# Attention products one batch later, one transfer for both heads' q and k, sink columns copied on chip, and gate logits in 32 matmuls

## What was changed

In attention, each product batch and the sinks' product come one batch later: `pv(p-1, 0)` stands at tile 1 of the next pair, `pv(p-1, 1)` at tile 3, `pv(p-1, 2)` and the sinks' product at tile 5. `turn_sinks` moves from tile 2 to tile 1, and `round_x` and `rest_x` of a pair move from tile 4 to tile 0 of the pair after the next. q and k of both heads come in three transfers for eight, with no transfer for the sinks' columns: GpSimd (for the first pair VectorE) copies them inside `k_sb`, which gets four more columns. v of a pair is loaded ahead of the `w_in` and `w_out` segments. The gate weights are laid twice, so that 32 matmuls give the logits.

```diff
+        def sink_columns(p):
+            k_p = k_sb[:, p % 2, :, :]
+            ends = [k_p[:, :, at:at + NS] for at in (0, PW)]
+            return ends, k_p[:, 0:1, NS:2 * NS].to_broadcast([P, QT - 1, NS])
+        def both_heads(a):
+            return a.rearrange("h r n -> (h r) n")[DH:3 * DH]
...
-            def load_qk(p, h):
...
+            def load_qk(p):
+                k_p = both_heads(kT[p])
+                sp.dma_start(q_sb[:, p % 2, :], both_heads(qT[p])).then_inc(qk_loaded[p % 2], 16)
+                sp.dma_start(k_sb[:, p % 2, 0:QT // 2, NS:PW],
+                             k_p.rearrange("d (a n) -> d a n", n=2 * P)).then_inc(qk_loaded[p % 2], 16)
+                sp.dma_start(k_sb[:, p % 2, QT // 2:QT - 1, NS:PW],
+                             k_p[:, P:SEQ - P].rearrange("d (a n) -> d a n", n=2 * P)).then_inc(qk_loaded[p % 2], 16)
...
-            load_first_qk(sp, 0)
-            for h in range(2):
-                load_qk(1, h)
+            sp.dma_start(q_sb[:, 0, 0:FRONT], q_0[:, 0:FRONT]).then_inc(qk_first, 16)
+            sp.dma_start(k_sb[:, 0, QT // 2:QT - 1, NS:PW],
+                         k_0[:, P:SEQ - P].rearrange("d (a n) -> d a n", n=2 * P)).then_inc(qk_second, 16)
+            sp.dma_start(k_sb[:, 0, 1:QT // 2, NS:PW],
+                         k_0[:, 2 * P:SEQ].rearrange("d (a n) -> d a n", n=2 * P)).then_inc(qk_third, 16)
+            load_qk(1)
...
             for p in range(1, PAIRS):
                 if p >= 2:
                     sp.wait_ge(scores_full, STEPS * (p - 1))
+                    load_qk(p)
+                if p >= 3:
+                    sp.wait_ge(x_full, p - 2)
                     for h in range(2):
-                        load_qk(p, h)
+                        load_v(p - 1, h)
                 sp.wait_ge(in_done, p)
                 sp.wait_ge(out_done, p)
                 load_segments(p)
-                if p >= 2:
-                    sp.wait_ge(x_full, p - 1)
-                    for h in range(2):
-                        load_v(p, h)
...
+            def lay_sinks(p):          # GpSimd, after normalise(p - 1, 1)
+                pool.wait_ge(qk_loaded[p % 2], 48 * ((p + 1) // 2))
+                ends, sinks = sink_columns(p)
+                for a in ends:
+                    last = pool.tensor_scalar(a, sinks, 1.0, 0.0, ALU.mult, ALU.add)
+                last.then_inc(sinks_laid, 1)
...
                 if t == 0 and p > 0:          # TensorE
                     turn(p - 1, 1)
                 if t == 1 and p > 0:
-                    pv(p - 1, 1)
+                    turn_sinks(p - 1)
+                    pv(p - 1, 0)
                 if t == 2 and p > 0:
-                    turn_sinks(p - 1)
                     turn(p - 1, 2)
                 if t == 3 and p > 0:
+                    pv(p - 1, 1)
+                if t == 4:
+                    turn(p, 0)
+                if t == 5 and p > 0:
                     pv(p - 1, 2)
                     pv_sinks(p - 1)
-                if t == 4:
-                    turn(p, 0)
-                if t == 5:
-                    pv(p, 0)
...
             back(PAIRS, 3)
+            back(PAIRS, 5)
...
-                for b in range(NB):
-                    s = b // 2
+                for s in range(2):
                     for c in range(2):
-                        if b % 2 == 0:
-                            ops += [(b, s, c, B11, c), (b, s, 2 + c, B21, c)]
-                        else:
-                            ops += [(b, s, c, B11, c), (b, s, c, T1, c), (b, s, 2 + c, B22, c)]
+                        ops += [(0, s, c, B11, c), (0, s, 2 + c, B21, c), (1, s, c, T1, c), (1, s, 2 + c, B22, c)]
...
+                if t == 0 and p > 1:          # ScalarE, in back
+                    round_x(p - 2)
                 if t == 0 and p > 0:
                     copy_pT(p - 1, 1, 0)
                     scale_probs(p - 1, 2)
...
-                    if t == 4 and p > 0:
-                        round_x(p - 1)
...
                 if t == 0 and p > 0:          # VectorE
                     normalise(p - 1, 2)
+                    if p > 1:
+                        rest_x(p - 2)
                     copy_pT(p - 1, 1, 1)
+                if t == 1 and p > 0:
+                    copy_sinkT(p - 1)
                 if t == 2:
                     normalise(p, 0)
                     if p > 0:
-                        copy_sinkT(p - 1)
                         copy_pT(p - 1, 2, 1)
                 if t == 4:
                     normalise(p, 1)
-                    if p > 0:
-                        rest_x(p - 1)
                     copy_pT(p, 0, 1)
...
+            dve.wait_ge(qk_first, 32)
+            ends, sinks = sink_columns(0)
+            for a in ends:
+                last = dve.tensor_copy(a, sinks)
+            last.then_inc(sinks_laid, 1)
```

More of the change, by code:

```diff
@@ L100, in solu_moe @@
         WG_AT = 32 * (NB - 1)
+        WG_TWIN = 64
         wg = sb("wg", [P, DC, WG_AT + P], F32R)
@@ L112, in solu_moe @@
         q_sb = sb("q_sb", [P, 2, SEQ], F32, in_a)
-        k_sb = sb("k_sb", [P, 2, QT - 1, PW], F32, in_a)
+        k_sb = sb("k_sb", [P, 2, QT - 1, PW + NS], F32, in_a)
         mask0 = sb("mask0", [P, P], F32, in_a)
@@ L213, in solu_moe @@
         qk_first, qk_second, qk_third = sem("qk_first"), sem("qk_second"), sem("qk_third")
+        sinks_laid = sem("sinks_laid")
         qk_loaded = [sem(f"qk_loaded{h}") for h in range(2)]
@@ L385, in _ @@
+        def both_heads(a):
+            return a.rearrange("h r n -> (h r) n")[DH:3 * DH]
+        q_0, k_0 = both_heads(qT[0]), both_heads(kT[0])
+        FRONT = 3 * P
         @block.sync
         def _(sp):
-            def load_qk(p, h):
[L388 to L398, removed]
+            def load_qk(p):
[5 more added lines that the diff above has]
+                             k_p[:, P:SEQ - P].rearrange("d (a n) -> d a n", n=2 * P)).then_inc(qk_loaded[p % 2], 16)
@@ L428, in _ @@
                 load_segments(p)
-                if p >= 2:
-                    sp.wait_ge(x_full, p - 1)
-                    for h in range(2):
-                        load_v(p, h)
+            sp.wait_ge(x_full, PAIRS - 2)
+            for h in range(2):
+                load_v(PAIRS - 1, h)
             def load_w1(u):
@@ L539, in _ @@
                 normalise(p, 1)
+                if p + 1 < PAIRS:
+                    lay_sinks(p + 1)
                 if p == 0:
@@ L654, in scores @@
                 if p == 0 and t == 0:
-                    pe.wait_ge(qk_first, 64)
+                    pe.wait_ge(qk_first, 32)
                 if p == 0 and t == 2:
-                    pe.wait_ge(qk_second, 64)
+                    pe.wait_ge(qk_second, 16)
                 if p == 0 and t == 3:
-                    pe.wait_ge(qk_third, 64)
+                    pe.wait_ge(qk_third, 32)
                 if p > 0 and t == 0:
-                    pe.wait_ge(qk_loaded[p % 2], 128 * ((p + 1) // 2))
+                    pe.wait_ge(qk_loaded[p % 2], 48 * ((p + 1) // 2))
+                if t == 2:
+                    pe.wait_ge(sinks_laid, p + 1)
                 for h in range(2):
@@ L667, in scores @@
                     rows_h = slice(64 * h, 64 * h + 64)
-                    w, at = width(t), k_from(t, h)
+                    w, at = width(t), 0 if h == 1 and t >= 2 else NS
                     pe.matmul(bank(k % S_BANKS)[:, 0:w], q_sb[rows_h, p % 2, t * P:(t + 1) * P],
@@ L912, in gate_logits @@
             def gate_logits():
-                pe.wait_ge(wg_ready, 2)
+                pe.wait_ge(wg_ready, 4)
                 pe.wait_ge(o_out, o_index(NB, 0))
                 ops = []
-                for b in range(NB):
-                    s = b // 2
+                for s in range(2):
                     for c in range(2):
-                        if b % 2 == 0:
-                            ops += [(b, s, c, B11, c), (b, s, 2 + c, B21, c)]
-                        else:
-                            ops += [(b, s, c, B11, c), (b, s, c, T1, c), (b, s, 2 + c, B22, c)]
-                for n, (b, s, c, m, k) in enumerate(ops):
-                    w = wg[:, c, WG_AT - 32 * b:WG_AT - 32 * b + P]
+                        ops += [(0, s, c, B11, c), (0, s, 2 + c, B21, c), (1, s, c, T1, c), (1, s, 2 + c, B22, c)]
+                for n, (j, s, c, m, k) in enumerate(ops):
+                    at = WG_AT - WG_TWIN * j - 32 * s
+                    w = wg[:, c, at:at + P]
                     for part in range(2):
@@ L984, in _ @@
         def _(act):
-            load_first_qk(act, 1)
+            act.dma_start(k_sb[:, 0, 0, NS:PW], k_0[:, 0:2 * P]).then_inc(qk_first, 16)
+            act.dma_start(q_sb[:, 0, FRONT:SEQ], q_0[:, FRONT:SEQ]).then_inc(qk_third, 16)
             def exp_tile(p, k):
@@ L1034, in _ @@
                     act.activation(wg[:, :, WG_AT:WG_AT + EXPERTS], wg_raw[:, :, :], ACT.Copy).then_inc(wg_ready, 1)
+                    at = WG_AT + WG_TWIN
```

(11 more changed lines are left out.)

## What the kernel has to compute

```python
# q, k, v: (2, 8, 768, 64) f32; n_sink 4, window 128
scores = q @ k.transpose(0, 1, 3, 2) / sqrt(64)
keep = (pos_k < 4) | ((pos_q - pos_k >= 0) & (pos_q - pos_k < 128))
a = softmax(where(keep, scores, -1e9))
x = (a @ v)                                  # as (1536, 512)
h = x @ w_in                                 # (1536, 1024)
s = h * softmax(h)
x = layer_norm(s) * g_ln @ w_out             # (1536, 512)
P = exp(x @ w_gate - max)                    # (1536, 8), then 8 rounds of
                                             # dividing rows and columns by their sums
out = sum(P[:, e:e+1] * (relu(x @ w1[e]) @ w2[e]) for e in range(8))
```

## The kernel as it stood

| what | value |
|---|---|
| median of three runs | 1267.88 us (1267.87 to 1268.62) |
| the profiled execution, its own time | 1269.56 us |
| its span in the profile | 1267.8 us |
| PE busy, share of the span | 1245.0 us, 98% |
| PE busy from 40 to 90 us, five stretches of 10 us | 9.22, 8.80, 8.56, 9.10, 8.59 us |
| DVE busy in the same stretches | 8.49, 7.89, 8.14, 8.32, 7.88 us |
| PE busy from 170 to 180 us | 10.00 us |
| granted TensorE clock, 20 to 30 us | 0.66 of full speed (1.00 in the other 10 us stretches up to 180 us) |
| DMA share, 0 to 30 us, three stretches | 0.77, 0.67, 0.72 |
| `wg` subtraction on VectorE at the end of the first pair (L1268) | 1.29 us, after 1.42 us of idle time |

### One profiled run, no edit

How to read it: one execution, slowest core, us unless ns; L and a number is a source line. 1 busy time by engine, 2 the same in 40 slices (tenths; PEclk the granted TensorE clock), 3 DMA queues, 4 the chain that set the end, 5 groups by cost and what they waited for, 6 DMA issues and landing times.

```text
span 1267.8 us, 18739 instructions
## 1 busy us (share of the span) xinstructions
PE 1245.0 (98%) x6462; PEld 1099.8 (87%) x6462; DVE 692.3 (55%) x1347; ACT 362.7 (29%) x823; POOL 524.6 (41%) x576
## 2 busy tenths in 40 slices
PE   6889999999999999999999999999999999999998
PEld 4556899998998999999999999999999999999997
DVE  5885645345665555555555555555555555555554
ACT  5774534332224222222222222222222222222221
POOL 5553313553443444444444444444444444444441
PEclk8999999999999999999999999999999999999999
DMA  6661000011111111111111111111111111111102
GB/s 160 171 144 47 1 1 1 17 34 34 34 34 34 34 34 34 34 33 33 33 33 33 33 33 33 33 33 33 35 36 38 40 33 33 33 33 34 34 17 100
DMA packets 62800, 53.17 MB, mean 42 GB/s; under 512 B 9889, under 2 KB 50081, under 8 KB 62753
## 3 DMA queue, kind: packets, MB, share of 16 engines
q1 hardware_dynamic: 61888, 52.04, 14.4%
q10 hardware_dynamic: 864, 0.53, 0.2%
HBM read 49.40 MB, written 3.15 MB: 41 GB/s over the span
## 4 chain that ended last, share of the span: by engine, by line
PE 94%; DVE 2%; ACT 2%; SPq 1%; issue 1%; POOL 1%; DMA 0%; DVEq 0%; ACTq 0%
PE ps L743 30%; PE ps L744 29%; PE ps L745 29%; PE ps L715 1%; PE ps L689 1%; PE ps L793 1%; PE ps L669 1%; DVE pT L1229 1%; PE ps L721 1%; PE ps L926 1%; ACT acc L1156 1%; ACT probs L990 1%; POOL probs L510 1%; ACT xw L1009 0%; DVE xw L1239 0%
## 5 line engine op out<-in xcount | busy, mean ns | idle before, releaser
L1462 DVE SCALAR_TENSOR_TENSOR acc<-ps,gate_now,acc 128x512 f32<-128x512 f32 x336 | 252.2, 751 | 166.2 <-PE ps L745 163.3
L743 PE MATMUL ps<-ring 128*128 128x512 f32 x768 | 300.6, 391 | 0.0
L744 PE MATMUL ps<-ring 128*128 128x512 f32 x768 | 299.8, 390 | 0.0
L745 PE MATMUL ps<-ring 128*128 128x512 f32 x768 | 299.2, 390 | 0.0
L1138 ACT ACTIVATE sums<-ps 128x384 f32<-128x384 f32 x192 | 94.2, 491 | 598.0 <-PE ps L745 598.0
L1438 DVE TENSOR_TENSOR sums<-ps,sums 128x384 f32<-128x384 f32 x192 | 106.8, 556 | 158.3 <-ACT sums L1138 107.1
L745 PEld LDWEIGHTS ps<-ring 128*128 128x128 f32 x768 | 144.2, 188 | 30.9
L743 PEld LDWEIGHTS ps<-ring 128*128 128x128 f32 x768 | 144.2, 188 | 27.9 <-DVE acc L1458 0.4
L744 PEld LDWEIGHTS ps<-ring 128*128 128x128 f32 x768 | 144.2, 188 | 25.8
L591 POOL TENSOR_TENSOR w_raw<-w_raw 128x256 f32<-128x256 f32 x32 | 23.7, 740 | 322.9 <-PE ps L745 322.9
L743 PE MATMUL ps<-xw,ring 128*128 128x384 f32 x448 | 152.4, 340 | 0.3 <-ACT sums L1138 0.2
(11 more groups left out here) (140 smaller groups left out, 1760.5 us busy)
## 6 DMA issues: line engine op xcount, KB each, us to landing
w_in<-w_exp SPq DMA_DIRECT2D x64, 256.0 KB, 3.2
w_raw<-w_exp SPq DMA_DIRECT2D x64, 128.0 KB, 2.6
w_raw<-w_exp SPq DMA_DIRECT2D x32, 256.0 KB, 3.1
v_sb<-v SPq DMA_DIRECT2D x16, 192.0 KB
out<-acc SPq DMA_DIRECT2D x12, 256.0 KB, 2.0
q_sb<-qT SPq DMA_DIRECT2D x14, 192.0 KB, 4.3
k_sb<-kT SPq DMA_DIRECT2D x14, 192.0 KB, 4.5
k_sb<-kT SPq DMA_DIRECT2D x16, 128.0 KB, 4.2
```

The lines of the kernel that those rows point to most:

```text
L743: pe.matmul(o, ws[0], xs[0], start=first, stop=False, skip_group_check=True)
L744: pe.matmul(o, ws[0], xs[1], start=False, stop=False, skip_group_check=True)
L745: return pe.matmul(o, ws[1], xs[0], start=False, stop=last, skip_group_check=True)
L1462: dve.scalar_tensor_tensor(out=acc[:, T, :], in0=y_bank(u, T), scalar=gate_now[:, T:T + 1], in1=acc[:, T, :], op0=ALU.mult, op1=ALU.add).t ...
```

## On the chip

The edit saved 0.93% of the run time.

| what | before | after |
|---|---|---|
| median | 1268.18 us (4 runs, 1267.87 to 1268.62) | 1256.91 us (4 runs, 1255.42 to 1257.68) |
| ratio to before, 95% interval | | 0.9907 (0.9896 to 0.9919) |
| profiled execution, its own time | 1269.56 us | 1256.94 us |
| its span | 1267.8 us | 1255.1 us |
| PE busy, share of the span | 1245.0 us, 98% | 1241.0 us, 99% |

The kernel is 11.3 us faster by the medians. The profiled execution before took 1.4 us more than its median, so the two spans differ by 12.7 us. In the kernel after, L679 is the scores' matmul (L669 before), L725 the product with v (L715), L731 the sinks' product (L721), L699 the transposes of `turn` (L689), L709 those of `turn_sinks` (L699) and L934 the logits (L926).

The account below looks back on a forecast made before the run. TensorE was taken as full from 170 us with a fixed tail, so gains come from attention's waits and the logits. 5 + 2.5 + 1.4 = about 9 us gave 1259 us, range 1252 to 1266.

Parts of the forecast that it names:

- Half of the gap in a pair goes, 0.7 us, over seven pairs 5 us: In attention at most 1.4 us a pair can go; with VectorE busy, half was forecast, 5 us over seven pairs.
- The wait sits on a loop through rounding, rest and copy of x to the next first batch: Between attention pairs, x's rounding, rest and first-batch copy, 79.85 to 82.1 us, must precede the next pair's first product.
- The loads are counted at the start alone: At the start, of 6.1 us waiting for k, the second wait, 1.5 us, goes and the first shrinks a little.
- At the start 2.5 us go: At the kernel's start, shorter waits for k, the late gate weights and the stall behind them together give 2.5 us.
- The stall behind the late gate weights shrinks: At the start, the late gate weights (1.42 us idle) and the 1.8 us stall behind them should shrink.
- The logits lose 1.4 us: The logits, in a full stretch of TensorE, lose 8 of 40 matmuls: 7.03 × 8/40 = 1.4 us.
- The way to a slower kernel: In attention VectorE masks late, TensorE waits in each tile 1, pair 13.5 us, about 1272 us; chance of slower 0.08.

## Afterwards

### Why the time came inside the range, and which steps failed

The main cause of the gain is that TensorE stopped waiting inside attention, and this took two things together: an order in which no product follows its copy at once, and q and k transfers fast enough for the shorter pair. With the order alone the kernel took 1271.10 us, slower than before (ratio 1.0016); with the loads alone 1265.90 us (0.9981); with all three parts 1256.91 us (0.9907). Of the 12.7 us between the two profiled spans, 2.3 us went at the start, 8.9 us in attention from the third pair on, and 1.4 us in the logits.

- *Half of the gap in a pair goes, 0.7 us, over seven pairs 5 us.* The size was low. In each of pairs three to seven 1.27 us went, from 12.57 to 11.30 us, 6.34 us together, and TensorE's named waits there fell from 7.2 to 1.2 us; about 2.6 us more went in the eighth pair and behind it. VectorE was to keep half of it. It did not: it is busy 44.6 of 50 us in place of 40.7, and TensorE's last wait, about 0.25 us a pair, is for ScalarE.
- *The wait sits on a loop through rounding, rest and copy of x to the next first batch.* This step failed. With the first batch alone moved behind the copy the kernel took 1271.65 us, and a pair 12.75 us: 0.54 us ahead of the products became 0.84 us ahead of the scores, since VectorE masks them behind the same rest and copy. The larger part of the lost time, 3.4 us, lies behind the eighth pair's first scores, where TensorE waited 1.70 us for VectorE and its clock then was at 0.50. What shortens the pair is the order of all the engines. Moving the sinks' transposes and copy alone gave 1264.17 us and a pair of 12.07 us; that wait, 0.43 us, the prediction had not counted by itself, and the profile had put it under GpSimd.
- *The loads are counted at the start alone.* In the sum they stand nowhere else, and that was wrong. Before, q and k came in time for a pair of 12.57 us; a shorter pair needs them earlier. With q and k loaded as before and all else new, TensorE waited 3.2 us for k in the same five pairs and the kernel took 1263.68 us. The prediction priced the removed waits and did not ask what would be next. That the loads of the same change met this need is luck as far as the forecast goes: it gave the gain in a pair to the order, and the order alone made the kernel slower. Which trait of the new transfers counts (128 rows, three in place of eight, no small pieces) stays open.
- *At the start 2.5 us go.* The size was right. The second pair began 2.27 us earlier: the first wait fell from 4.6 to 3.9 us, the second, 1.5 us, went, and a new one of 0.8 us, put under GpSimd's fill of `wg`, came. Inside the second pair nothing was won: the 2.29 us by which it is shorter are products that now come behind the third pair's first scores. TensorE's waits there rose from 3.1 to 4.1 us, and the clock made up for it: it was at 0.50 from about 20.0 to 26.8 us before, and from about 19.4 to 22.8 us after.
- *The stall behind the late gate weights shrinks.* It did not: 1.8 us before, 1.9 us after. The weights were taken 2.2 us earlier (by ScalarE at 13.9 us, before at 16.1 us), but VectorE's two small subtractions ran beside GpSimd's large ones. From the timeline after:

```profile
14.02 1.27 POOL L532 TENSOR_TENSOR xw<-w_raw,xw 128x512 fp32r<-128x512 f32 x1
...
14.27 2.27 DVE L1286 TENSOR_TENSOR wg<-wg_raw,wg 128x32 fp32r<-128x32 f32 x2 [1.04 <-ACT wg L1045]
...
15.24 1.26 POOL L538 TENSOR_TENSOR w_end<-w_raw,w_end 128x512 fp32r<-128x512 f32 x1
...
16.89 0.82 PE L679 MATMUL ps<-k_sb,q_sb 64*128 64x260 f32 x4 [1.89 <-DVE a_stat L1219]
```

  The two subtractions, 32 and 16 elements a row, end at 16.5 us, just as GpSimd's second one does, and the masks that TensorE waits for come behind them. Two subtractions are not the whole of it: with the new loads alone there is one, of 1.18 us, and the 128x4 step behind the masks then took 0.86 us and ended at 16.54 us with GpSimd's second subtraction, and a stall of 1.8 us stood again. That moving them would free the second pair was not tried.
- *The logits lose 1.4 us.* 7.03 us became 5.62 us.
- *The way to a slower kernel: VectorE masks late and TensorE waits for score banks, a pair of 13.5 us, 1272 us.* This is what happened when the first batch alone was moved, at a pair of 12.75 us. (0.93 us over seven pairs, less the 2.5 and 1.4 us, would have been about 1270.5 us by its own terms.) In the whole change the rest of x stands in the first tile of a pair, and the wait does not appear from the third pair on.

### What to carry to other kernels

When a stage is shortened, price the transfers behind it as well: a load that just fitted behind the old stage becomes the next wait, and a part of a change can be worth more in the whole than alone. The new loads alone brought 2.4 us; with q and k put back to the old transfers the whole change took 1263.68 us, 6.8 us more than with the new ones, and its trace puts 3.3 us of that into pairs three to seven and 3.1 us ahead of them. Moving one waiting product away only helps if the wait was for its input and not for an engine which other work queues behind; look at what that engine does next. The name beside a wait can be a bystander: here the bank's copy was the cause and another engine's work was named.

### What the runs showed of the hardware

For q and the first part of k, twice the bytes in one transfer over 128 rows landed in little more time than half of them took over 64: 4.4 us against 4.3, and 5.0 against 4.5. The pages' lists of DMA issues give KB each and the median us from issue to landing. Before:

```profile
q_sb<-qT SPq DMA_DIRECT2D x14, 192.0 KB, 4.3
k_sb<-kT SPq DMA_DIRECT2D x14, 192.0 KB, 4.5
```

And after:

```profile
q_sb<-qT SPq DMA_DIRECT2D x7, 384.0 KB, 4.4
k_sb<-kT SPq DMA_DIRECT2D x7, 384.0 KB, 5.0
```

The rest of k, the last of the three to be issued, does not follow: 128 KB and 4.2 us became 256 KB and 5.7 us.

In the first 10 us the core loaded 176 GB/s at a DMA share of 0.77 before, and 287 GB/s at 0.83 after, where more of v and the first weights are among them; with the new order alone, a stretch of old q and k transfers ran at 197 GB/s with all DMA engines busy (a share of 1.08 from 36 to 40 us), and in the kernel after the new ones ran at 369 GB/s from 2.5 to 4.0 us (1.05). The sinks' small pieces went at the same time as the old transfers, and these are eight, to either half in turn, so how much of the difference is due to the rows was not separated.

VectorE's subtraction of 32 elements a row took 1.07 us and that of 16 elements 1.28 us, each beside a GpSimd subtraction of about 1.27 us; before, the one of 32 elements took 1.29 us. In the timeline above VectorE's two end at about 15.3 and 16.54 us, and GpSimd's two at 15.29 and 16.50 us; what ties them was not separated. A 128x4 step of VectorE with one input tile, 0.17 us at other places, took 0.86 us before, from 18.02 to 18.88 us, beside a GpSimd subtraction that ran from 17.59 to 18.85 us.

With the new order alone TensorE's granted clock fell from 1.00 to 0.50 of full speed twice after 30 us: for some 7 us behind a wait of 1.81 us and for some 10 us behind one of 1.50 us. Behind a wait of 1.37 us in the same run, and one of 1.24 us with q and k loaded as before, it stayed at 1.00.
